# A linear-attention and two-expert-layer kernel: one wait moved, and large buffers placed at multiples of 128 bytes

**Profile.** How to read it: one execution, slowest core, us unless ns; L and a number is a source line. 1 busy time by engine, 2 the same in 40 slices (tenths; PEclk the granted TensorE clock), 3 DMA queues, 4 the chain that set the end, 5 groups by cost and what they waited for, 6 DMA issues and landing times.

```text
span 1087.4 us, 27000 instructions
## 1 busy us (share of the span) xinstructions
PE 1027.7 (95%) x11103; PEld 890.6 (82%) x11103; DVE 573.5 (53%) x1064; ACT 494.2 (45%) x1007; POOL 325.2 (30%) x288
## 2 busy tenths in 40 slices
PE   3799999999999849999999999999997999999997
PEld 3699999999998737888788888888876988898986
DVE  3667777777777446443433433334554355544555
ACT  2566666666666335342332423334343243433433
POOL 4666555566556000020200200202014122221222
PEclk9899999999999969999999999999998899999999
DMA  8333434433310162010100100101034054235532
GB/s 144 65 68 74 78 80 81 80 66 75 71 42 17 25 210 87 1 58 1 59 0 0 58 0 0 58 0 54 5 124 166 1 175 136 78 135 175 175 110 93
DMA packets 135818, 79.51 MB, mean 73 GB/s; under 512 B 78840, under 2 KB 126464, under 8 KB 135712
## 3 DMA queue, kind: packets, MB, share of 16 engines
q1 hardware_dynamic: 133312, 73.27, 25.0%
q10 hardware_dynamic: 2400, 4.72, 1.2%
HBM read 63.03 MB, written 14.94 MB: 72 GB/s over the span
## 4 chain that ended last, share of the span: by engine, by line
PE 59%; DVE 1%; POOL 1%; DMA 1%; ACT 1%; issue 0%; DVEq 0%; SPq 0%; ACTq 0%
PE m_hid L1520 28%; PE m_out L1520 28%; PE m_out L1541 2%; PE m_out L1550 1%; DMA m_stage<-in_moe_w_in_dram 1%; POOL m_acc L1161 1%; DVE m_ex_lo L1433 1%; DVE m_early_weights L1305 0%; ACT m_early_weights L1180 0%; POOL m_early_weights L1154 0%; ACT m_x_f L1223 0%; ACT m_early_weights L1239 0%; DVE m_early_weights L1438 0%; SPq L1050 0%; DVE m_act_r L1417 0%
## 5 line engine op out<-in xcount | busy, mean ns | idle before, releaser
L1417 DVE SCALAR_TENSOR_TENSOR m_act_r<-m_act_r,m_sb_col 128x512 f32<-128x512 f32 x96 | 79.2, 825 | 156.7 <-ACT m_act_r L1203 156.7
L1154 POOL TENSOR_TENSOR m_early_weights<-m_stage,m_early_weights 128x384 fp32r<-128x384 f32 x64 | 70.6, 1105 | 244.1 <-ACT m_early_weights L1239 243.6
L1203 ACT ACTIVATE m_act_r<-m_hid 128x512 f32<-128x512 f32 x96 | 57.1, 595 | 154.0 <-PE m_hid L1520 153.9
L1139 POOL TENSOR_TENSOR m_sq<-m_x_f 128x512 f32<-128x512 f32 x15 | 15.2, 1041 | 341.0 <-ACT m_x_f L1223 341.0
L1520 PE MATMUL m_out<-m_early_weights,m_g_hi 128*128 128x384 f32 x448 | 116.2, 340 | 0.0
L1520 PE MATMUL m_hid<-m_x_hi,m_early_weights 128*128 128x512 f32 x288 | 100.0, 409 | 15.1 <-DVE m_x_lo L1311 15.1
L1206 ACT ACTIVATE m_g_hi<-m_act_r,m_sb_col 128x512 fp32r<-128x512 f32 x96 | 69.5, 724 | 97.3 <-DVE m_act_r L1417 97.3
L1520 PE MATMUL m_hid<-m_ex_hi,m_early_weights 128*128 128x512 f32 x336 | 112.6, 396 | 0.9 <-DVE m_ex_lo L1433 0.9
L1420 DVE SCALAR_TENSOR_TENSOR m_g_lo<-m_act_r,m_sb_col,m_g_hi 128x512 fp32r<-128x512 f32 x96 | 73.0, 760 | 76.1 <-ACT m_g_hi L1206 76.1
L582 DVE TENSOR_TENSOR a_resid_b<-a_vb,a_solve 128x384 bf16<-128x384 f32 x144 | 78.2, 551 | 53.7 <-PE a_solve L809 32.2
L1520 PE MATMUL m_hid<-m_x_hi,m_late_weights 128*128 128x512 f32 x288 | 97.8, 393 | 0.0
(11 more groups left out here) (203 smaller groups left out, 2422.4 us busy)
## 6 DMA issues: line engine op xcount, KB each, us to landing
m_stage<-in_moe_w_dram SPq DMA_DIRECT2D x32, 384.0 KB, 6.8
m_w_raw<-in_moe_w_dram SPq DMA_DIRECT2D x32, 384.0 KB, 7.1
a_b_rows<-in_beta_dram SPq DMA_DIRECT2D x48, 128.0 KB, 3.7
m_x_raw<-x2T_scratch SPq DMA_DIRECT2D x8, 768.0 KB, 5.3
out_dram<-m_acc SPq DMA_DIRECT2D x7, 768.0 KB, 4.5
a_k_raw<-in_k_dram SPq DMA_DIRECT2D x24, 192.0 KB, 3.6
a_q_raw<-in_q_dram SPq DMA_DIRECT2D x48, 96.0 KB, 2.8
a_v_raw<-in_v_dram SPq DMA_DIRECT2D x24, 192.0 KB, 4.4
```

The lines of the kernel that those rows point to most:

```text
L1154: nc.gpsimd.tensor_tensor(w1_part(1, f), w1_raw[:, :, c], f32(w1_part(0, f)), ALU.subtract).then_inc(e["w1_lo_ready"], 1)
L1203: nc.scalar.activation(act_r[:, f % RING, :], hid[f % RING][:, :], ACT.Relu).then_inc(s["relu_ready"], 1)
L1417: nc.vector.scalar_tensor_tensor(out=rr, in0=rr, scalar=sb_col[:, 0:1], in1=rr, op0=ALU.mult, op1=ALU.mult).then_inc(s["sq_ready"], 1)
```

**Starting point.**

| buffers | before | rest | rest after the change |
|---|---|---|---|
| attention: `beta_rows` (21088) to `y_T` (205280), all large ones | 21088 to 205280 | 96 | 0 |
| `stage`, `early_weights`, `x_raw`, `x_hi`, `x_lo`, `g_hi`, `g_lo`, `x2_f` | 16512 to 133248 | 0 | 0 |
| `w2_raw` | 150272 | 0 | 0 |
| `late_weights`, and `ex_hi` in its place | 162592 | 32 | 0 |
| `ex_lo`, `acc` | 168736, 174880 | 32 | 0 |

**Reference program.**

```python
# 1. delta-rule attention; q, k, v: (4, 8, 768, 48), beta: (4, 8, 768)
k_n = k / (norm(k) + 1e-6)
for t in range(768):
    y[t]  = q[t] @ state
    state = state + beta[t] * outer(k_n[t], v[t] - k_n[t] @ state)
x = y, transposed to (3072 tokens, 384)

# 2. one dense layer; w_in: (384, 2048), w_out: (2048, 384)
h = x @ w_in
x = (s * relu(h)**2 + b) @ w_out

# 3. routed layer, 8 experts; w1: (8, 384, 1024), w2: (8, 1024, 384)
logits = normalised(x) @ normalised(expert_emb).T / tau
expert, gate = argmax(logits), its softmax weight
for e in range(8):                       # for the tokens of expert e
    out[mask] = gate * (relu(x[mask] @ w1[e]) @ w2[e])
```

**Change tried.** Two things are done.

The wait for `zeroed` leaves DVE's code in front of item 0 and is placed in item 0 before its first L1478, which is the first instruction that reads or writes `acc`. Nothing else of DVE's order changes, and POOL's clearing stays where it is.

In the attention a tensor of 32 bytes, `a_pad`, which nothing uses, goes in front of `beta_rows`. In the second function `w2_raw`, `late_weights`, `ex_hi`, `ex_lo` and `acc` are allocated directly behind `x2_f`, ahead of the small tables, and `gate_now` joins the small tables. All large buffers then start at multiples of 128 bytes. No instruction is added, removed or resized by this.

```diff
         large_id = sb("a_large_id", [C, LB], F16)
+        sb("a_pad", [C, 8], F32)
         beta_rows = sb("a_beta_rows", [N, S], F32)
...
         x2_f = sb("x2_f", [P, KD, T])
+        w1_raw = stage[:, 0:2, :].rearrange("p s n -> p (s n)").rearrange("p (k f) -> p k f", k=KD)
+        w2_raw = sb("w2_raw", [P, KE, DM])
+        with nc.sbuf_tensor("m_late_weights", [P, KF - KE, 4, DM], F32R) as late_weights:
+            pass
+
+        ex_hi, ex_lo = (sb(n, [P, KD, T], F32R) for n in ("ex_hi", "ex_lo"))
+        acc = sb("acc", [P, NB, DM])
+
         sb_col = sb("sb_col", [P, 2])
+        gate_now = sb("gate_now", [P, SUB])
         ones = sb("ones", [P, 1])
...
-        w1_raw = stage[:, 0:2, :].rearrange("p s n -> p (s n)").rearrange("p (k f) -> p k f", k=KD)
-        w2_raw = sb("w2_raw", [P, KE, DM])
-        gate_now = sb("gate_now", [P, SUB])
-        with nc.sbuf_tensor("m_late_weights", [P, KF - KE, 4, DM], F32R) as late_weights:
-            pass
-
-        ex_hi, ex_lo = (sb(n, [P, KD, T], F32R) for n in ("ex_hi", "ex_lo"))
-        acc = sb("acc", [P, NB, DM])
...
-            def item(j, t=None):
+            def item(j, t=None, zeroed=False):
...
                 dve.wait_ge(e["gate_ready"], j + 1)
+                if zeroed:
+                    dve.wait_ge(e["zeroed"], NT)
                 for n_sub in range(SUB):
...
             for j in range(EARLY):
                 if j == 0:
-                    dve.wait_ge(e["zeroed"], NT)
                     dve.wait_ge(r["first_ready"], 1)
-                item(j, j)
+                item(j, j, zeroed=j == 0)
```

**Outcome.** Run time went down by 1.8%.

The changed kernel takes 1075.49 us (median of 4 runs, 1074.98 to 1077.4), the kernel before 1095.18 us beside it (4 runs, 1094.96 to 1096.75): a ratio of 0.982, between 0.9803 and 0.9837, or 19.7 us less. Forecast were 1071.8 us and 23.3 us less; the time lies in the range of 1066 to 1082.5. The profiled execution of the changed kernel took 1075.5 us (span 1073.7), where the sum made against the profiled execution of before said 1065.8.

The account below looks back on a forecast made before the run. TensorE, busy 95% of the span, was taken as the bound, losing time to a wait, half clock and slower-paced matmuls. Gains of 12.95 + 6.4 + 3.0 + 1.0 = 23.3 us from 1095.1 gave 1071.8 us, range 1066 to 1082.5.

Parts of the forecast that it names:

- The wait: Item 0: without the wait PE's idleness goes and the router runs at full clock; 12.95 us, between 10.9 and 14.5.
- the clock's fall: Item 0's router: the clock falls once, near its end, giving back 1.55 us; bounds 0 and 3.6.
- rival B: Item 0: PE takes up the router earlier but stays at half clock; 17.9 us saved, 1077.2 us; chance 0.13.
- The tiles: Six tiles: aligned late_weights save 6.67 ns a matmul; 6.4 us in all, bounds 5.0 and 7.4.
- The items: Seven items: aligned ex_hi/ex_lo make matmuls faster; 3.0 us, at most 4.6, at least 1.2.
- my lower bound: Items: faster pace reached only after a whole group, little more than 17 matmuls gain; 0.17 us an item, 1.2 in all.
- Attention: Attention: four-byte matmuls gain 1.0 us from alignment, between 0 and 1.5; 16-bit matmuls gain 0.
- The step from the profiled execution to the median: Whole kernel: the median's 6.0 us above the profiled execution carried over; 1065.8 us profiled, 1071.8 median.
- A: Tiles and items: alignment is not the cause, perhaps address range or buffer pairing; only the wait counts; 1082.1 us; chance 0.11.
- C: Attention: new addresses make matmuls collide; from 4.0 ns more each the kernel is slower, at 6.67 ns 1110.2 us; chance 0.02.
- the signs I had named: Changed kernel: L1444's wait gone; L1541 near 2.6 us; one clock dip around router's end; late groups 2.04; attention within 1.5 us.

Follow-up runs that it names:

- wait_only: Kernel before with only the wait for zeroed moved, old layout: 1082.44 us, ratio 0.9901 (0.9866 to 0.9936).
- ex_shift32: Changed kernel with 32 unused bytes behind late_weights, so only ex_hi, ex_lo and acc shift: 1072.93 us, one run.
- pair_groups: Changed kernel with PE's up and down groups put in pairs in all items: 1069.32 us, ratio to before 0.977 (0.9746 to 0.9794).
- before_again: The kernel before, unchanged, run and profiled once more: 1094.48 us beside 1094.66, ratio 1.0003; its profiled execution took 1091.39 us.
- attention_pad_only: Kernel before with only the unused 32 bytes in front of attention's large buffers: 1095.16 us, ratio 0.9999 (0.9984 to 1.0014).
- shift32_new_place: Changed kernel with a 32-byte buffer in front, shifting late_weights, ex_hi, ex_lo and acc by 32 bytes: 1081.91 us, ratio 0.9903.
- split_item0: Changed kernel with item 0's router cut in two around the fourth up group: 1072.7 us, ratio to before 0.9816 (0.9781 to 0.9851).
- pair_and_split: pair_groups with item 0's router also cut in two around the fourth up group: 1071.13 us, ratio to before 0.9785 (0.976 to 0.981).
- shift64_new_place: Changed kernel with a 64-byte buffer in front, shifting late_weights, ex_hi, ex_lo and acc by 64 bytes: 1083.37 us, one run.
- layout_only: Changed kernel with the wait back in its old place: 1083.11 us, ratio to before 0.9915 (0.9885 to 0.9944).

**Why the prediction was right or wrong.**

**The wait: right in its mechanism, its size too large.** The idleness is gone (the list of waits of PE has `PE m_out L1544 <- DVE m_g_lo L1446` with 0.2 us), the clearing hides, L1446 is not held up (1.27 us for two, 1.29 before), and nothing new waits. The term that failed is the clock's fall: 1.55 us back for one fall near the router's end, and 3.6 as the bound from the 3.4 us after which it fell in the tiles. It fell after 2.4 us, in the first part of the router (3.13 instead of 2.6 us); then the second part took 5.11 instead of 2.67, and the down group 4.05 instead of 2.11. The head became 9.7 us shorter, not 12.95, below my bound of 10.9. In wait_only it fell late and 12.05 were saved in the head (11.1 with the rest), in ex_shift32 in between (17.24 us of head, 11.0 saved). So both my forecast and rival B (7.5 saved and a router at half clock throughout) are the ends of one thing: a router in which the clock falls at a moment that varies. I gave them separate chances, and took a fall seen in one execution for the earliest possible. Even there I misread it: the fall at 704.30 came 3.3 us after its router's start, not 3.4, and another execution has 2.4.

**The tiles: right.** 6.4 us forecast from 6.67 ns a matmul, 5.7 to 6.4 measured with half of the half-clock time taken off (418.5 to 419.1 against 412.7 to 412.8). The groups between late ones came down to 2.04 too, and the 27 that open a tile brought nothing.

**The items: right in direction, about half the size.** 3.0 were forecast for seven items, which is 2.6 for the six behind item 0; 1.5 were measured in these. The question I had left open, whether the faster pace survives the change from 512 to 384 columns when everything is aligned, is answered by the groups: it does not, a change costs 0.041 and 0.026 us also in the changed kernel. The gain is nearly that of my lower bound: the 27 up matmuls that open an item went from 6.38 to 6.22 us, close to the 0.17 of that bound, and the five later up groups from 2.098 to 2.081 each, 0.09 together. The 0.02 to 0.03 us that I had hoped for in the down groups did not come (2.107 and 2.106). pair_groups, with half of the changes, gave back the 0.2 us an item in items 1 to 4.

**Attention: 1.0 forecast, 0 measured.** The lower bound was the truth; the pace of 0.111 us is the same at a multiple of 128 and 96 bytes past.

**The step from the profiled execution to the median: useful, but with luck.** 13.6 us between the two spans would have said 1081.5 for the changed kernel. Starting from the median of before was closer, since its profile happened to have less half-clock time (14.0 us in its tiles; before_again had 19.5 and attention_pad_only 28.1). But the 6.0 us between profile and median do not carry over to the changed kernel: its profiled execution took 1075.5 us, its median is 1075.49, and the 1065.8 forecast for a profiled execution was 9.7 too low. Of the 19.7 us measured, the stages account for 6.3 + 9.7 + 1.5 = 17.5. The terms of the sum were thus 5.8 us too large together, and 2.2 us that no term stands for brought the total nearer. They are of the size that half-clock time in the tiles makes between executions (28.1 us in attention_pad_only against 17.3 in the changed kernel are worth 5.4), but I can't assign them, nor say whether the changed kernel loses the clock less often or did so by chance.

**The rivals.** A fell: 1081.91 and 1083.37 us with the new order and shifted late weights, late groups at 2.10. Its number was met, but by taking the alignment away. The Trainium skill's rule, "SBUF — State Buffer", "Specifications (TRN2)", that a penalty comes with crossing into a new line of 16 bytes, does not describe what is seen here: 32 and 64 are both multiples of 16, and both cost 6.67 ns a matmul of 512 columns. B came true in its second half: no idleness, and the router's second part at half clock. Its price of 1077.2 us is nearer to the measured 1075.49 than my 1071.8, and the 9.7 us of the head are nearer to its 7.5 than to my 12.95. (The 10.4 that its price adds is the layout's 6.4 + 3.0 + 1.0; it equals the router's 10.4 us by coincidence.) Of the signs I had named, L1541's 2.6 us and the dip around the router's end did not come; the others did. C fell: attention kept its pace.

**Still open:** what sets the moment at which the clock falls; why items 5 and 6 gain more from the pairs than 0.2 us; the 0.9 us in the items between the kernel before and shift32_new_place; what a start at other distances than 32 and 64 bytes past a multiple of 128 would cost.

**What to carry to other kernels.**

Look in the chain of waits for equal groups with unequal times: a stationary operand whose buffer starts off a multiple of 128 bytes (32 or 64 bytes) cost 233.3 instead of 226.7 ns a matmul here, 3%, in 864 matmuls, with no wait and no idle time to show it; ordering the large buffers in front of the small tables took it away. A wait that stands in front of work that does not need what it waits for costs its length, here 7.5 us, and a slow clock may follow it: put it where the data is first used. And where sparse matmuls (short moving operands) stand together, take the time at which the clock falls as unknown, between their start and their end, and let the range hold both.

**What the runs showed of the hardware that was not expected.**

- The clock can fall while PE is busy without a gap with sparse matmuls: after 2.4 us of them in the changed kernel, after 5.0 us in wait_only, at the end of the second of two pieces of 2.6 us with nine dense matmuls between (split_item0), and among these dense matmuls (pair_and_split). In the second function it came back only among matmuls of 512 or 384 columns.
- How often it falls varies between executions of one kernel: in before behind three of the five routers of the tiles, in its repeat behind four, with 14.0 and 19.5 us at half clock in the tiles. The times of before in one group of runs go from 1090.08 to 1096.76 us.
- A change of the number of columns between matmuls costs: with aligned buffers 0.041 us to 512 and 0.026 us to 384 columns. With `ex` 32 bytes past, the group of 384 columns takes only 0.005 us more than its own pace (2.085), with 64 bytes past that of 512 only 0.028 more (2.068).
- Shifting the moving operand by 32 bytes costs less in these alternating groups (0.6 us in the 432 up matmuls of six items, 1.4 ns each) than shifting the stationary one in the tiles (6.67 ns), and shifting it by 64 bytes costs nothing that can be seen.
- The stores of `acc` land in 3.9 us (median) where it was 4.5. That is not the distance from a multiple of 128: they take 3.9 us in shift32_new_place too, with `acc` 32 bytes past, and 4.5 in shift64_new_place. Nor is it the layout alone: layout_only, with the changed kernel's layout, has 4.4. The cause is open. The tail stayed at 13.5 us. The row of DMA issues (out<-in, engine, count, KB each, median us to landing):

```profile
out_dram<-m_acc SPq DMA_DIRECT2D x7, 768.0 KB, 3.9
```
